# Two of VectorE's four softmax-statistics operations rewritten as scalar-tensor-tensor, with tables of constants

**Profile.** How to read it: one execution, slowest core, us unless ns; L and a number is a source line. 1 busy time by engine, 2 the same in 40 slices (tenths; PEclk the granted TensorE clock), 3 DMA queues, 4 the chain that set the end, 5 groups by cost and what they waited for, 6 DMA issues and landing times.

```text
span 734.0 us, 12338 instructions
## 1 busy us (share of the span) xinstructions
PE 708.1 (96%) x3924; PEld 606.7 (83%) x3924; DVE 421.3 (57%) x663; ACT 328.8 (45%) x634; POOL 399.6 (54%) x471
## 2 busy tenths in 40 slices
PE   6899999999999999999999999999999999999997
PEld 4666666666666599999999999889999999999986
DVE  5887888888887344522355555533452235555653
ACT  5777788787877411111334333431111133334343
POOL 4767877878777723424745445363342464545531
PEclk9899999999999999999999999999999999999999
DMA  7324334432422211102211122223110221122102
GB/s 228 100 84 143 97 89 117 142 91 88 126 71 99 74 57 54 37 27 79 70 61 57 58 84 58 100 80 133 45 43 21 79 71 57 57 62 81 57 14 86
DMA packets 25115, 58.33 MB, mean 79 GB/s; under 512 B 3476, under 2 KB 5524, under 8 KB 25096
## 3 DMA queue, kind: packets, MB, share of 16 engines
q1 hardware_dynamic: 23368, 54.94, 24.8%
q10 hardware_dynamic: 1728, 3.15, 1.2%
HBM read 51.43 MB, written 3.15 MB: 74 GB/s over the span
## 4 chain that ended last, share of the span: by engine, by line
PE 48%; DVE 28%; ACT 12%; issue 10%; DVEq 1%; DMA 0%; SPq 0%; ACTq 0%
PE bank L876 11%; PE bank L878 11%; PE bank L877 11%; DVE work_c L756 10%; PE bank L815 6%; DVE work_a L753 5%; ACT work_a L588 4%; ACT g_high L473 4%; PE bank L801 4%; DVE minus_max L677 4%; DVE pt L654 3%; DVE row_alone L663 3%; PE bank L832 3%; ACT work_b L586 3%; PE bank L835 2%
## 5 line engine op out<-in xcount | busy, mean ns | idle before, releaser
L343 POOL TENSOR_TENSOR gate_cell<-identity 1x1 f32<-1x1 f32 x151 | 28.8, 190 | 277.0 <-PE bank L878 255.5
L756 DVE TENSOR_TENSOR work_c<-work_a,work_b 128x384 f32<-128x384 f32 x64 | 78.5, 1227 | 73.9 <-ACT work_a L588 73.9
L677 DVE TENSOR_REDUCE minus_max<-bank 128x1 f32<-128x768 f32 x96 | 91.4, 953 | 36.2 <-PE bank L835 35.7
L504 ACT ACTIVATE weights<-bank,minus_max 128x768 f32<-128x768 f32 x96 | 86.7, 903 | 37.5 <-DVE minus_max L677 35.3
L436 POOL TENSOR_TENSOR ring_low<-ring_raw,ring_high 128x512 fp32r<-128x512 f32 (+2 forms) x52 | 99.2, 1908 | 4.3
L876 PE MATMUL bank<-x_high,ring_high 128*128 x288 | 96.4, 335 | 0.2 <-issue 0.2
L877 PE MATMUL bank<-x_low,ring_high 128*128 x288 | 96.2, 334 | 0.0
L878 PE MATMUL bank<-x_high,ring_low 128*128 x288 | 96.2, 334 | 0.0
L386 POOL TENSOR_SCALAR weights<-weights,row_inv,row_uniform 128x768 f32<-128x768 f32 x96 | 93.3, 978 | 0.0
L876 PE MATMUL bank<-y_high,ring_high 128*128 128x384 f32 x256 | 87.3, 341 | 5.1 <-ACT work_b L586 5.1
L801 PE MATMUL bank<-identity,weights 128*128 128x128 f32 x576 | 84.6, 278 | 7.7 <-DVE pt L654 6.0
(11 more groups left out here) (91 smaller groups left out, 1352.4 us busy)
## 6 DMA issues: line engine op xcount, KB each, us to landing
ring_raw<-w_up SPq DMA_DIRECT2D x12, 768.0 KB, 4.4
ring_raw<-w_in SPq DMA_DIRECT2D x32, 256.0 KB, 2.7
out_raw<-w_out SPq DMA_DIRECT2D x32, 256.0 KB, 2.7
q_raw<-q_t SPq DMA_DIRECT2D x16, 384.0 KB, 4.4
k_raw<-k_t SPq DMA_DIRECT2D x16, 384.0 KB, 5.6
both_raw<-q_t SPq DMA_DIRECT2D x16, 192.0 KB, 3.3
both_raw<-k_t SPq DMA_DIRECT2D x16, 192.0 KB, 3.4
v_raw<-v_r SPq DMA_DIRECT2D x16, 192.0 KB, 2.4
```

The source lines that it names most:

```text
L504: nc.scalar.activation(weights[:, i, :].rearrange("p (j k) -> p j k", j=2), bank[:, 2 * (i % 2):2 * (i % 2) + 2, 0:HALF], ACT.Exp, bias=mi ...
L677: nc.vector.tensor_reduce(minus_max[:, s:s + 1], bank[:, 2 * (i % 2):2 * (i % 2) + 2, 0:HALF], AX.XY, ALU.max, negate=True).then_inc(max_r ...
L756: nc.vector.tensor_tensor(work_c[:, j, :], work_a[:, j, :], work_b[:, j, :], ALU.add).then_inc(g_ready, 1)
```

**Starting point.**

| what | value |
|---|---|
| time, median of 3 runs | 737.29 us (735.98 to 737.52) |
| the profiled execution | 735.81 us, span 734.0 us |
| busy over the span | TensorE 96%, VectorE 57%, ScalarE 45%, GpSimd 54% |
| chain that ended last, by engine | TensorE 48%, VectorE 28%, ScalarE 12%, issue 10% |
| `row_alone` (L663) in that chain | 3% of the span |
| granted TensorE clock | 0.995 |

**Computes.**

```
B, H, S, D = 2, 8, 768, 64                        # float32 throughout
mask   = bucket(q @ proj) == bucket(k @ proj)     # 6 sign bits per row give its bucket
scores = where(mask, q @ k^T / 8, -1e9)
scores = scores - max(scores, rows)
attn   = exp(scores);  attn = attn / (sum(attn, rows) + 1e-9)
x   = attn @ v                                    # regrouped to 1536 x 512
h   = max(max(x @ w1, x @ w2), x @ w3);  y = h @ w_out          # 768 wide, back to 512
u   = y @ w_in                                                  # 2048 wide
g   = where(u >= 1, u, where(u <= -1, 0, (u + 1)**2 / 4))
out = g @ w_out2
```

**Change tried.** The first two statistics operations compare the negated maximum with 1e9 and multiply the result by a constant. They did so as tensor-scalar operations with two constants in the instruction. They become scalar-tensor-tensor operations: the comparison still has its constant in the instruction, and the factor comes from a 128x3 tile in SBUF that holds it in every element. Two such tiles are added and filled once at the start. The results are the same numbers.

```diff
+    alone_three = sb("alone_three", [P, GROUP])
+    even_three = sb("even_three", [P, GROUP])
...
+        nc.vector.memset(alone_three[:, :], ALONE)
+        nc.vector.memset(even_three[:, :], 1.0 / S)
...
-            nc.vector.tensor_scalar(row_alone[:, cols], minus_max[:, cols], MASKED, ALONE,
-                                    ALU.is_ge, ALU.mult).then_inc(stats_parts, 1)
-            nc.vector.tensor_scalar(row_uniform[:, cols], minus_max[:, cols], MASKED, 1.0 / S,
-                                    ALU.is_ge, ALU.mult).then_inc(stats_parts, 1)
+            nc.vector.scalar_tensor_tensor(row_alone[:, cols], minus_max[:, cols], MASKED, alone_three[:, :],
+                                           ALU.is_ge, ALU.mult).then_inc(stats_parts, 1)
+            nc.vector.scalar_tensor_tensor(row_uniform[:, cols], minus_max[:, cols], MASKED, even_three[:, :],
+                                           ALU.is_ge, ALU.mult).then_inc(stats_parts, 1)
```

**Effect.** Change in run time: -0.3%.

The kernel after takes 734.06 us (median of 14 runs, 733.46 to 735.14), the kernel before 735.93 us in 14 runs beside it (734.99 to 739.88). The ratio is 0.997, with a 95% interval of 0.9959 to 0.9982; by the medians it is 1.9 us or 0.25% faster. The prediction was 737.5 us, about no change, with 735 as the lower end of its range. The three runs that it started from had a median of 737.29 us; over 14 runs the same kernel lies 1.4 us lower.

The account below looks back on a forecast made before the run. It took the change to act only in the attention pipeline, where GpSimd holds VectorE's first statistics operation in either form. The 737.3 us before plus 0.2 us for slower unheld operations gave about 737.5 us, range 735 to 739.5.

Parts of the forecast that it names:

- The step that failed: Attention pipeline: the change acts there alone, where TensorE waits at times for VectorE's transposed halves and maxima.
- two new tiles cost nothing but their fills: Start of the kernel: two more 128x3 fills fall in the time VectorE waits for the first load.
- The start of the sum: Whole kernel: the time before the change, taken as 737.3 us, to which 0.2 us was added.
- operations that slip past GpSimd or miss it: Each round of the loop: small shifts let an operation in ahead of GpSimd or miss it, a microsecond or two either way.
- the statistics are held in either form: First attention statistics operation: GpSimd's tensor-tensor operations hold the new form like the old, so the wait stays.
- One case: Attention statistics: existing scalar-tensor-tensor `row_sum_eps`, 38.99 to 40.69 us, held until GpSimd's `q_main` ended at 40.67 us.
- A term of the wrong sign: Attention statistics: unheld, the new form costs 6 ns more over 64 operations, 0.4 us, perhaps half on the chain.
- The rival that was named: Attention statistics: scalar-tensor-tensor mostly escapes the hold, saving about 15 us, to 722 us; faster by over 0.2% had chance 0.2.

**Why the prediction was wrong.**

The prediction was 737.5 us, with a range of 735 to 739.5 us; measured were 734.06 us after and 735.93 us before.

**The cause of the measured 1.9 us is the place of TensorE's operands in SBUF, not the operations.** The change declares two small tables in the middle of the list of tiles, and all tiles behind them move up by 64 bytes. With that, the 24 hidden matmuls of a round of the gated feed-forward loop, which stream `y` against the ring of weights, start every 173.5 ns instead of every 176.7 ns. Over 24 rounds this makes 1.8 us of the 2.25 us by which the feed-forward part is shorter; the mixing matmuls (`g` with `out`) give another 0.3 us. An unused tile of 64 bytes in the same place, with the old operations, took 734.84 us beside 736.16 of before, and its feed-forward part 461.16 us, against 463.38 before and 461.13 after the change. The new operations with their tables out of the way took 736.04 us, and the feed-forward part 463.36 us. The change with the move taken out is no change. That `y` is what counts for the hidden matmuls is shown by two kernels that differ in the place of `y`'s two tiles alone: 173.6 ns with them moved, 176.7 without.

**The step that failed: that the change acts in the attention stage alone.** The prediction took its sum from the instructions that the diff replaces and let two new tiles cost nothing but their fills. The other 480 us of the kernel weren't in the sum, even as a source of scatter. Yet there, in unchanged code, lay the 2.25 us. From 376 to 468 us TensorE is busy for 92.00 of 92 us at a granted clock of 1.00, so that 1.8% on the pace of its hidden matmuls goes into the time undiminished.

**The start of the sum was 1.4 us too high.** It began at 737.29 us, the median of three runs; 14 runs of the kernel before have a median of 735.93 us. From there the same sum gives about 736.1 us, still 2.1 us above what was measured. A range of the same width around it, 733.6 to 738.1 us, would hold 734.06 us, but by its width and not by its mechanism: it was meant for operations that slip past GpSimd or miss it. The profiled execution's 735.81 us was there to be read as a sign.

**Right: the statistics are held in either form.** The first statistics operation took 894 ns in the mean before and 877 after, although its work takes about 150. In the kernel after it stands from 141.75 to 143.74 us, and GpSimd's subtraction of two SBUF tiles ends at 143.71 us. The argument was that an existing scalar-tensor-tensor operation had once taken 1.70 us, until 0.02 us after such a subtraction ended. One case was a thin ground for it, but it held: the same operation took 1.69 us after the change, and of the 32 rewritten first operations 29 were held until a GpSimd tensor-tensor operation ended, as were 29 of 32 in the old form. The Trainium skill, "SBUF — State Buffer", section "SBUF: two separate sides", says that a VectorE operation with two SBUF inputs and a GpSimd operation that reads SBUF exclude each other for the whole instruction. For the new form the trace agrees. The old form, with one SBUF tile and two constants, was held as well, so two inputs instead of one change nothing here.

**A term of the wrong sign, too small to matter.** Unheld, the new form was put at 162 ns against 156 of the old, for 0.4 us in all. The 162 ns were worked out from 6.8 us less one held case of 1.7 us over 31 operations, which is 165; the trace has 163. They came from an operation with other operands: `row_uniform`, the second rewritten operation, takes 150 ns in the mean after the change against 156 before, so the new form is 6 ns quicker. The feed-forward part starts at 254.30 us, against 254.12 before, in one execution each.

**The rival that was named did not happen either.** It had the new form escape GpSimd and save 15 us. What came is a third thing. A reader of the diff alone could have named it as a possibility (tiles move), but not its sign: with only `g` and the tiles behind it moved by the same 64 bytes, the feed-forward part took 465.10 us, 1.7 us more than before.

**What stays open.** The rule of the places isn't found. For the hidden matmuls, starts on a multiple of 128 bytes (all moved by 32 bytes) gave 176.5 ns, and all moved by 128 bytes gave 173.5, though within 128 bytes the places are those of before. The mixing matmuls went from 229.0 to 233.4 ns when `g` and the tiles behind it moved and `out` stayed, and kept 228.8 when `out` moved with them by 64 bytes; this speaks for the distance between the two operands, but no run moved `out` or `g` alone. Nor is the place of a matmul's own operands all: with every tile moved by 64 bytes the first 36 hidden matmuls of a batch start every 176.6 ns, and with `h` left where it was and `y` in the same moved place every 173.5 ns. In the kernel after they keep the pace of the `h` product before them and change to the quicker one only behind TensorE's first wait. But that an earlier pace is simply carried on doesn't fit either: with `h` left in place the 36 also follow, without a pause, a product at 176.7 ns, and are quick from their first few on. What sets the pace there stays open.

**What to carry to other kernels.**

Before a gain or loss of the size seen here (0.25%) is put down to the operations that were changed, take the addresses out: run the kernel before with an unused tile of the same bytes, and the change with its new tiles at the end. Where TensorE is busy without a break, compare the distance between the starts of its matmuls, stage by stage, in both traces; two traces whose stages differ where the code doesn't are the sign. And to get VectorE's small operations past GpSimd, scalar-tensor-tensor in place of tensor-scalar didn't help here (877 ns in the mean instead of 894).

**What the runs showed of the hardware.**

Matmuls of the same shape and types, at a granted clock of 1.00, start 173.3 to 176.7 ns apart in the mean (384 columns) and 228.8 to 233.4 ns apart (512 columns), in kernels whose code for these matmuls is the same and differs only in where tiles of SBUF begin. The pace of a kind of block comes back in the second batch of the same execution.

A VectorE operation on 128x3 with about 0.15 us of work was held by a GpSimd tensor-tensor operation in 29 of 32 cases, up to 2.05 us, in both the tensor-scalar and the scalar-tensor-tensor form; each ended 0.02 to 0.03 us after GpSimd's.

The Trainium skill, "TensorE: Matmul & The Clock Gate", section "Wait — 56ns, not 53.3ns?", gives the distance of back-to-back matmuls on the full clock as the columns divided by 2.4 GHz and about 2.5 ns more. That would be, as an estimate, 162.5 ns for 384 columns and 215.8 ns for 512. Here every matmul has a weight load of its own and the data are fp32r, and the trace has 11 to 18 ns more than that, how much depending on where the tiles begin. The measurement decides.
